# Warm-up matmuls, reordered key products, a later wait for the mix, and second weights split by two engines

## What was changed

TensorE first runs 18 matmuls on a tile of ones. In the start, the products of key block c come ahead of the scores of block c-1. `mix_split` is awaited just before the mix is used, in tile 0. ScalarE casts all of the first up weights before `x_hi`, and casts the second down weights before the second up weights. The low part of the second up weights stays with GpSimd, ahead of the first subtraction of the maxima; that of the second down weights moves to VectorE. ScalarE runs one Exp at the start; memsets, the `one_less` operation and some running maxima change places. The two loads of the second weights change their order.

```diff
--- before.py
+++ after.py
@@ -62,9 +62,12 @@
     SUMS_AT = (5, 6, 7)
     MAX_AT = (11, 12, 13)
 
-    FIRST_EXP_AT = {7: 0, 9: 1, 10: 2, 12: 3, 13: 4, 15: 5}
+    FIRST_EXP_AT = {8: 0, 9: 1, 10: 2, 12: 3, 13: 4, 15: 5}
     FIRST_SUMS_AT = 4
-    W2_HI_AT = {3: 0, 4: 1, 5: 2, 6: 3, 8: 4, 10: 5, 12: 6, 14: 7}
+
+    W2_HI_AT = {0: 4, 1: 5, 2: 6, 3: 7, 4: 0, 5: 1, 6: 2, 7: 3}
+    W2_LO_AT = {3: 0, 4: 1, 5: 2, 6: 3}
+    WARM_UP = 18
     CAST_ON_ACT = (1, 3, 5, 7, 9, 11, 13, 15)
 
     SQ = 32
@@ -188,8 +191,10 @@
         down0_hi_made = sem("down0_hi_made")
         up0_lo_made = sem("up0_lo_made")
         down0_lo_made = sem("down0_lo_made")
-        w2_hi = sem("w2_hi")
-        w2_lo = sem("w2_lo")
+        up1_hi_made = sem("up1_hi_made")
+        up1_lo_made = sem("up1_lo_made")
+        down1_hi_made = sem("down1_hi_made")
+        down1_lo_made = sem("down1_lo_made")
         mix_mul = sem("mix_mul")
         mix_hi_made = sem("mix_hi_made")
         mix_split = sem("mix_split")
@@ -307,8 +312,8 @@
             sp.dma_start(w_in1T_sb, w_in1T).then_inc(w_in[2], DMA)
             sp.dma_start(w_raw[0][:], w_in1).then_inc(w_in[0], DMA)
             sp.wait_ge(pooled_made, KV_CHUNKS)
+            sp.dma_start(w_raw2[:, FF:2 * FF], w_out2).then_inc(w_in[4], DMA)
             sp.dma_start(w_raw2[:, 0:FF], w_in2).then_inc(w_in[3], DMA)
-            sp.dma_start(w_raw2[:, FF:2 * FF], w_out2).then_inc(w_in[4], DMA)
             load_queries(2)
             spread_max(0)
             spread_inverse(0)
@@ -328,6 +333,8 @@
 
         @block.gpsimd
         def _(pool):
+            nc.gpsimd.memset(f32(ones[:]), 1.0).then_inc(ones_made, 1)
+            nc.gpsimd.memset(f32(g_hi[:, 0, :]), 1.0).then_inc(ones_made, 1)
             nc.gpsimd.memset(ident[:], 0.0).then_inc(ident_made, 1)
             pool.wait_ge(ident_made, 1)
             nc.gpsimd.affine_select(out=ident[:], in_=ident[:], compare_op=ALU.not_equal, fill=1.0, base=0,
@@ -378,17 +385,14 @@
                     nc.gpsimd.tensor_tensor(exp_sum[:], (s_sb[:, 0, :] if c == 1 else exp_sum[:]), s_sb[:, c, :],
                                             ALU.add).then_inc(exp_sum_done, 1)
 
-            def second_lo(m):
-                hi, lo = ((up_hi[1], up_lo[1]), (down_hi[1], down_lo[1]))[m]
-                for i in range(PIECES):
-                    pool.wait_ge(w2_hi, m * PIECES + i + 1)
-                    nc.gpsimd.tensor_tensor(lo[:, piece(i)], w_raw2[:, m * FF + i * PIECE:m * FF + (i + 1) * PIECE],
-                                            f32(hi[:, piece(i)]), ALU.subtract).then_inc(w2_lo, 1)
+            def second_up_lo(i):
+                pool.wait_ge(up1_hi_made, i + 1)
+                nc.gpsimd.tensor_tensor(up_lo[1][:, piece(i)], w_raw2[:, piece(i)], f32(up_hi[1][:, piece(i)]),
+                                        ALU.subtract).then_inc(up1_lo_made, 1)
 
             nc.gpsimd.memset(warm[:], 0.0).then_inc(warm_made, 1)
             nc.gpsimd.memset(lines_max[:], 0.0).then_inc(lines_cleared, 1)
             nc.gpsimd.memset(lines_inv[:], 0.0).then_inc(lines_cleared, 1)
-            nc.gpsimd.memset(f32(ones[:]), 1.0).then_inc(ones_made, 1)
             keys_values_lo(0)
             pool.wait_ge(q_hi_made, 1)
             nc.gpsimd.tensor_tensor(q0_lo[:], q0_raw[:], f32(q0_hi[:]), ALU.subtract).then_inc(q_split, 1)
@@ -407,10 +411,10 @@
             for i in range(PIECES):
                 first_up_lo(i)
 
+            for i in range(PIECES):
+                second_up_lo(i)
             subtract_max(0)
-            second_lo(0)
             queries_lo(2)
-            second_lo(1)
             sum_exponentials(0)
             with pool.Fori(1, TILES - 2) as t:
                 subtract_max(t)
@@ -508,8 +512,8 @@
             def second_hi(i):
                 m, j = divmod(i, PIECES)
                 act.wait_ge(w_in[3 + m], DMA)
-                nc.scalar.copy((up_hi, down_hi)[m][1][:, piece(j)],
-                               w_raw2[:, i * PIECE:(i + 1) * PIECE]).then_inc(w2_hi, 1)
+                nc.scalar.copy((up_hi, down_hi)[m][1][:, piece(j)], w_raw2[:, i * PIECE:(i + 1) * PIECE]).then_inc(
+                    (up1_hi_made, down1_hi_made)[m], 1)
 
             def tile(t, attend, score):
                 exp_at = FIRST_EXP_AT if first(t) else EXP_AT
@@ -538,6 +542,7 @@
                     act.wait_ge(out_stored, t * DMA)
                 nc.scalar.copy(out_sb[:], ps_y2[:]).then_inc(out_made, 1)
 
+            nc.scalar.activation(warm_out[:], warm[:], ACT.Exp)
             for c in range(KC):
                 keys_values_hi(c)
                 if c == 0:
@@ -552,20 +557,19 @@
                     first_exponentials_hi(c - 1)
                 if c == KC - 2:
                     first_up_hi(0)
+            for i in range(1, PIECES):
+                first_up_hi(i)
+            first_down_hi(0)
             attended_hi(0)
-            first_down_hi(0)
+            first_down_hi(1)
             scores_to_sbuf(0, KC - 1)
             act.wait_ge(mix_mul, 1)
             nc.scalar.copy(mix_hi[:], mix_ps).then_inc(mix_hi_made, 1)
-            relu_hi(0, 0)
-            first_up_hi(1)
-            first_down_hi(1)
-            relu_hi(0, 1)
-            first_up_hi(2)
-            first_down_hi(2)
-            relu_hi(0, 2)
-            first_up_hi(3)
-            first_down_hi(3)
+            for f in range(LAG):
+                relu_hi(0, f)
+                if f < 2:
+                    first_down_hi(2 + f)
+                second_hi(W2_HI_AT[f])
             tile(0, True, True)
             with act.Fori(1, TILES - 2) as t:
                 tile(t, True, True)
@@ -687,6 +691,11 @@
                 nc.vector.tensor_tensor(down_lo[0][:, piece(i)], w_raw[1][:, piece(i)], f32(down_hi[0][:, piece(i)]),
                                         ALU.subtract).then_inc(down0_lo_made, 1)
 
+            def second_down_lo(i):
+                dve.wait_ge(down1_hi_made, i + 1)
+                nc.vector.tensor_tensor(down_lo[1][:, piece(i)], w_raw2[:, FF + i * PIECE:FF + (i + 1) * PIECE],
+                                        f32(down_hi[1][:, piece(i)]), ALU.subtract).then_inc(down1_lo_made, 1)
+
             def relu_lo(t, f):
                 dve.wait_ge(act_done, t * UPS + (f + 1))
                 nc.vector.scalar_tensor_tensor(g_lo[:, f % RING, :], ps_h[:, f % RING, :], 0.0,
@@ -718,6 +727,8 @@
             def tile(t, attend, score):
                 for f in range(LAG, CH):
                     relu_lo(t, f)
+                    if first(t) and f in W2_LO_AT:
+                        second_down_lo(W2_LO_AT[f])
                     if first(t) and f == FIRST_SUMS_AT:
                         first_down_lo(PIECES - 1)
                         first_inverse()
@@ -743,8 +754,6 @@
                     for f in range(LAG):
                         relu_lo(t + 1, f)
 
-            dve.wait_ge(alpha_in, DMA)
-            nc.vector.tensor_scalar(one_less[:], alpha_sb[:], -1.0, 1.0, ALU.mult, ALU.add).then_inc(alpha_made, 1)
             first_max_at = {7: 1, 9: 2, 11: 3}
             for c in range(KV_CHUNKS):
                 dve.wait_ge(kv_in[c % KV_RING], DMA * (c // KV_RING + 1))
@@ -755,10 +764,14 @@
                 if c == 2:
                     dve.wait_ge(q0_in, DMA)
                     nc.vector.tensor_copy(q0_hi[:], q0_raw[:]).then_inc(q_hi_made, 1)
-                if c == 6:
+                    dve.wait_ge(alpha_in, DMA)
+                    nc.vector.tensor_scalar(one_less[:], alpha_sb[:], -1.0, 1.0, ALU.mult, ALU.add).then_inc(alpha_made, 1)
+                if c == 5:
                     queries_hi(0)
-                if c == 9:
+                if c == 8:
                     chunk_max(0, 1)
+                if c == 10:
+                    chunk_max(0, 2)
             last_keys_lo()
             first_chunk_max(KC - 2)
             first_chunk_max(KC - 1)
@@ -770,14 +783,13 @@
                 if c < KC:
                     nc.vector.tensor_tensor(banks0[c], banks0[c], max_row0[:], ALU.subtract).then_inc(diff0_done, 1)
             dve.wait_ge(lines_cleared, 2)
-            chunk_max(0, 2)
+            chunk_max(0, 3)
+            chunk_max(0, 4)
             attended_lo(0)
-            chunk_max(0, 3)
 
             dve.wait_ge(sums0_made, 1)
             first_sums_turned()
             first_down_lo(0)
-            chunk_max(0, 4)
             relu_lo(0, 0)
             chunk_max(0, 5)
             dve.wait_ge(mix_hi_made, 1)
@@ -873,7 +885,7 @@
             def up(t, m, f):
                 src_hi, src_lo = ((x_hi, x_lo), (y_hi, y_lo))[m]
                 if first(t) and f % (CH // PIECES) == 0:
-                    pe.wait_ge((up0_lo_made, w2_lo)[m], f // (CH // PIECES) + 1)
+                    pe.wait_ge((up0_lo_made, up1_lo_made)[m], f // (CH // PIECES) + 1)
                 if f == 0:
                     pe.wait_ge((x_hi_made, y_hi_made)[m], t + 1)
```

(16 more changed lines are left out.)

## The program it belongs to

```python
# q (1, 12288, 128), kv (1, 384, 32, 128), w_sr (128, 128)
kv_pool = kv.reshape(B, H // 4, 4, W // 4, 4, C).mean(axis=(2, 4))   # 768 keys
k = v = kv_pool.reshape(B, -1, C) @ w_sr
s = (q @ k.transpose(0, 2, 1)) / np.sqrt(C)
s = s - s.max(-1, keepdims=True)
a = np.exp(s)
x = (a / (a.sum(-1, keepdims=True) + 1e-09)) @ v
h = x @ w_in                                  # 128 -> 2048
x = (np.maximum(h, 0.0) + alpha * np.minimum(h, 0.0)) @ w_out
h = x @ moe2_w_in                             # 128 -> 2048
out = (h * (1.0 / (1.0 + np.exp(-1.702 * h)))) @ moe2_w_out
```

## Baseline

| | before |
|---|---|
| median of 3 runs | 1316.33 us (1314.33 to 1317.95) |
| profiled execution | 1315.72 us |
| its span | 1313.9 us |
| PE busy | 1282.6 us (98%) |
| DVE busy | 987.4 us (75%) |
| ACT busy | 906.9 us (69%) |
| POOL busy | 411.3 us (31%) |
| chain that ended last | PE 94%, DVE 3%, ACT 1%, DMA 1% |

### Profiler output for the unedited kernel

One profiled execution on the slowest core, in us unless ns is written; L12 is line 12 of the kernel. 1 busy time (PEld: TensorE's weight loads), 2 busy tenths in 40 slices (PEclk: granted clock), 3 DMA queues, 4 the chain that ended last, 5 costly groups with the idle time before them and its releaser, 6 DMA issues.

```text
span 1313.9 us, 19605 instructions
## 1 busy us (share of the span) xinstructions
PE 1282.6 (98%) x5624; PEld 1051.7 (80%) x5624; DVE 987.4 (75%) x1742; ACT 906.9 (69%) x1571; POOL 411.3 (31%) x318
## 2 busy tenths in 40 slices
PE   4899999999999999999999999999999999999998
PEld 3677888888888888888888888888888888888886
DVE  5788868778778687787786777877867778778765
ACT  2676767777677777777767777677677776776765
POOL 2493152240431522404315225043152250440400
PEclk9999999999999999999999999999999999999999
DMA  8100000010010000000100000001000000000000
GB/s 322 63 19 33 10 24 24 8 32 16 16 32 8 24 24 10 30 18 14 32 8 24 24 13 28 24 8 32 8 24 24 15 25 24 8 24 8 17 17 8
DMA packets 17935, 36.81 MB, mean 28 GB/s; under 512 B 3456, under 2 KB 3584, under 8 KB 17280
## 3 DMA queue, kind: packets, MB, share of 16 engines
q1 hardware_dynamic: 17632, 36.54, 8.6%
q10 hardware_dynamic: 288, 0.07, 0.0%
HBM read 30.22 MB, written 6.39 MB: 28 GB/s over the span
## 4 chain that ended last, share of the span: by engine, by line
PE 94%; DVE 3%; ACT 1%; DMA 1%; POOL 0%; issue 0%; ACTq 0%
PE ps_y L801 14%; PE ps_y L805 14%; PE ps_y L802 13%; PE ps_h L801 13%; PE ps_h L805 13%; PE ps_h L802 13%; PE ps_x L805 2%; PE ps_x L801 2%; PE ps_x L802 2%; PE ps_s L801 2%; PE ps_s L805 2%; PE ps_s L802 2%; DVE g_lo L702 1%; DVE g_hi L700 0%; DMA alpha_sb<-alpha 0%; DVE running_max L608 0%
## 5 line engine op out<-in xcount | busy, mean ns | idle before, releaser
L692 DVE SCALAR_TENSOR_TENSOR g_lo<-ps_h,g_hi 128x512 fp32r<-128x512 f32 x384 | 262.3, 689 | 190.5 <-ACT g_hi L494 185.4
L366 POOL TENSOR_TENSOR s_sb<-s_sb,max_sb 128x512 f32<-128x512 f32 x138 | 178.5, 1330 | 683.6 <-DMA max_sb<-max_row 683.6
L498 ACT ACTIVATE g_full<-ps_h 128x512 f32<-128x512 f32 x384 | 229.8, 599 | 190.0 <-PE ps_h L805 179.4
L494 ACT ACTIVATE g_hi<-ps_h 128x512 fp32r<-128x512 f32 x384 | 226.2, 596 | 146.8 <-PE ps_h L805 146.3
L805 PE MATMUL ps_y<-g_lo,down_hi 128*128 128x512 f32 x768 | 299.8, 390 | 0.6 <-DVE g_lo L702 0.6
L801 PE MATMUL ps_y<-g_hi,down_hi 128*128 128x512 f32 x768 | 299.4, 390 | 0.6 <-DVE g_hi L700 0.5
L802 PE MATMUL ps_y<-g_hi,down_lo 128*128 128x512 f32 x768 | 299.0, 389 | 0.0
L702 DVE TENSOR_TENSOR g_lo<-g_full,g_hi 128x512 fp32r<-128x512 f32 x384 | 267.0, 701 | 42.2 <-ACT g_hi L502 35.6
L805 PEld LDWEIGHTS ps_y<-g_lo,down_hi 128*128 128x128 f32 x768 | 144.3, 188 | 32.7 <-DVE g_lo L702 2.8
L801 PEld LDWEIGHTS ps_y<-g_hi,down_hi 128*128 128x128 f32 x768 | 144.3, 188 | 31.5 <-issue 0.9
L378 POOL TENSOR_TENSOR exp_sum<-exp_sum,s_sb 128x512 f32<-128x512 f32 x92 | 140.5, 1527 | 89.6 <-ACT s_sb L475 88.9
(11 more groups left out here) (162 smaller groups left out, 1706.7 us busy)
## 6 DMA issues: line engine op xcount, KB each, us to landing
kv_raw<-kvT SPq DMA_DIRECT2D x12, 512.0 KB, 5.1
inv_sb<-inv_row SPq DMA_DIRECT2D x24, 256.0 KB, 3.1
outT<-out_sb SPq DMA_DIRECT2D x24, 256.0 KB, 2.0
q_raw<-qT SPq DMA_DIRECT2D x23, 256.0 KB, 2.7
max_sb<-max_row SPq DMA_DIRECT2D x23, 256.0 KB, 3.1
w_raw<-w_out SPq DMA_DIRECT2D x1, 1024.0 KB, 8.4
g_full<-w_in1T SPq DMA_DIRECT2D x1, 1024.0 KB, 10.4
w_raw<-w_in SPq DMA_DIRECT2D x1, 1024.0 KB, 12.4
```

What stands on the lines that cost most here:

```text
L366: nc.gpsimd.tensor_tensor(s_sb[:, c, :], s_sb[:, c, :], max_sb[:], ALU.subtract).then_inc(diff_done, 1)
L494: nc.scalar.activation(g_hi[:, f % RING, :], ps_h[:, f % RING, :], ACT.Relu).then_inc(act_done, 1)
L498: nc.scalar.activation(g_full[:, f % RING, :], ps_h[:, f % RING, :], ACT.Gelu_apprx_sigmoid).then_inc(act_done, 1)
L692: nc.vector.scalar_tensor_tensor(g_lo[:, f % RING, :], ps_h[:, f % RING, :], 0.0, f32(g_hi[:, f % RING, :]), ALU.max, ALU.subtract).then_i ...
```

## A guess before measuring

Only stretches of the first 110 us change, with the loads finally bounding the start's last pooling. Gains of 5, 0.5, 2 and 2.5 us less two costs of about 1 us sum to 8 us: 1308.3 us, range 1303.5 to 1313.0.

## On the chip

The kernel now needs 0.57% less time.

The changed kernel takes 1307.88 us (median of 5 runs, 1307.64 to 1308.14). The kernel before took 1314.33 us beside it (median of 5, 1314.06 to 1317.95). The medians differ by 6.5 us. The ratio of the means is 0.9943, with a 95% interval of 0.9929 to 0.9958: faster by 0.57%, about 7.5 us. The spans of the two profiled executions differ by 7.8 us (1313.9 and 1306.1 us). The profiled execution of the kernel before took 1315.72 us, 1.4 us more than this median, so marks from one trace of each kernel leave room for a difference of that size.

The account below looks back on a forecast made before the run.

Parts of the forecast that it names:

- The start: Key blocks before tile 0: issuing the next block's products first removes most TensorE waits for k_lo, 5.1 us; gain 5 us.
- The 18 matmuls: Start, before the first pooled keys: cost nothing; whether they keep TensorE at its faster pitch is open; gain 0.5 us.
- The wait for the mix: Ahead of tile 0: TensorE's 2.0 us wait for mix_lo goes, perhaps the reduced clock of 0.93 too; gain 2 us in all.
- The casts ahead of x_hi: Before tile 0: three casts of the first weights put ahead of x_hi cost about 1 us.
- The second weights: Tile 0: moving GpSimd's subtractions gives 2.5 us back; last score subtractions wait for GpSimd, VectorE slowed, cost about 1 us.

## Review

### Why the prediction was right, and where its terms were not

The prediction said 1308.3 us, and 1307.88 us was measured, inside the range of 1303.5 to 1313.0. It forecast a gain of 8 us from 1316.33 us; beside the changed kernel the kernel before took 1314.33 us, and the gain was 6.5 us by the medians and 7.8 us by the traces. That the sum came so close is partly luck: errors of its terms cancelled.

**The main cause.** The time fell chiefly because the start of the kernel, up to ScalarE's copy of the row of tile 0's maxima, became 5.3 us shorter (39.17 to 33.86 us). The rest, 2.8 us, lies between the first `up` matmul of tile 0 and the division that ends the first part of tile 1 (87.0 to 84.2 us); this stretch is called the way below.

**The start: 5 us forecast, 5.3 measured, by half another way.** The prediction gave all of it to TensorE's four waits of 1.25 us for the low part of the keys, which issuing the next block's products first was to remove. With the old order put back alone, those waits came back with 5.3 us in all, but the maxima were copied only 2.8 us later. The new order mostly put other waits in their place: TensorE now waits 3.4 us for the low part of the second tile's queries and 5.2 us for the pooling, and its waits up to that copy are 11.0 us where they are 12.0 us with the old order. The other 2.0 us are its own matmuls, which came back to a pitch of 0.23 us earlier (busy 22.7 and not 24.7 us). The other half of the start was not in the prediction at all. With VectorE's wait for alpha ahead of the first pooling and ScalarE's table load of 1.28 us at its first use put back, the maxima were copied 2.3 us later. In the trace of the kernel before, both stand on the chain that ended last: the alpha transfer until 6.2 us, and the table load at 10.07 us. Each of these figures comes from one trace, and the mark scatters by 1.2 us among kernels with the same start; the medians, 2.5 and 3.0 us longer, say the same.

The Trainium skill (ScalarE: Activation LUTs, section What ACT_TABLE_LOAD costs) gives about 1283 ns for the load, the same for every set; this case's traces agree, with 1.28 us. It gives a further drain of about 1380 ns for a switch. With the table load put back at its first use, the scaling of the keys starts at 11.27 us, right behind the load's end at 11.26 us, so that no drain after the load is seen at this first use.

**The 18 matmuls: 0.5 us forecast, 0.1 us in the trace.** They did bring the pitch of a 512-column matmul from 0.43 to 0.23 us, but TensorE then idled 3.1 us before the second block of keys, and from about 12 to 21 us it ran at 0.43 us again, at a granted clock of 0.58 from 10 to 20 us. Without them it came back to 0.23 us at the same time, and the maxima were copied 0.1 us later; the medians leave room for up to about 1 us.

**The wait for the mix: 2 us forecast, none measured.** This is the step that failed most plainly. TensorE waited 2.0 us for the low part of the mix before the change, but the wait was not what set the end of the stretch: there the chain of work that ended last runs through VectorE from 51.2 to 62.2 us, past the wait. With the wait put back alone in the changed kernel TensorE idled 0.9 us, and the way stayed at 84.2 us. VectorE is over 97% busy from 50 to 70 us of the changed kernel and sets the pace, so an idle of TensorE, and a granted clock of 0.83 as well, is made up for at the next wait. With the old split of the second weights, which takes that work off VectorE, the wait was not tried.

**The casts ahead of x_hi: 1 us of cost forecast, 1.4 us of gain measured.** The prediction counted three casts; four moved, three of the up weights and one of the down weights. From the copy of the maxima to the cast of x_hi it takes 11.44 us, with the casts early or late: with them late ScalarE had stood idle for 2.8 us before x_hi. With the casts put back alone the way became 1.4 us longer. Most of it is one running maximum of VectorE, which took 1.78 us beside GpSimd's subtractions for these weights and 0.68 us where early casts had let GpSimd finish them first.

**The second weights: 2.5 us forecast back and 1 us of cost, 4.2 and 3.3 measured.** The direction was right and both sizes were too small. With the old split put back alone, the stretch from the division of tile 0 to that of tile 1 was 4.2 us longer and the one from the first `up` to the division of tile 0 was 3.3 us shorter, a net of 0.9 us for the change against 1.5 forecast. The window of 90 to 100 us that the prediction read for GpSimd's weight subtractions holds its additions of the exponentials; the subtractions had ended at 89.3 us, and delayed the additions. The cost was undersized because the work put on VectorE runs beside GpSimd's on the other half: a `down_lo` takes up to 1.18 us there, one of the first weights 1.76 us, and 0.67 us alone. TensorE then waits 2.1 us for the low part of one relu.

The Trainium skill (SBUF — State Buffer, section Who interferes with whom) says that a VectorE instruction with two SBUF inputs contends with a GpSimd instruction that reads SBUF, and that the order of issue decides who is blocked. The traces agree on the first: 1.69 and 1.76 us against 0.69 us for a subtraction with both inputs in SBUF, and no change for one that reads PSUM and SBUF (0.64 us).

**The sum.** Undone singly, the parts cost 2.8, 2.3, 1.4, 0.9, 0.1 and 0 us, 7.5 in all, against 8.1 us of lead at tile 1's division. The missing 0.6 us is less than the scatter of the start's marks; it may also lie in what was not undone alone, such as the order of VectorE's maxima, or in parts that stand in for one another.

### What to carry to other kernels

A wait that an engine shows is worth its length only if no other engine sets the pace of the stretch: read first who is busy all the time there and where the chain that ended last runs, and take the wait as worth nothing if that is another engine. When removing waits in a pipeline of several engines, count the gain only up to the next bound (here the pooling and a query split, 8.6 us of waits where the old order has 8.6 us for the low parts of keys and queries), and look at the first instructions of the chain, where a wait for a transfer that nothing needed yet and a table load stood in the way, worth 2.3 us together. Moving work to another engine pays only by the difference of what it costs at either place, measured beside its new neighbours and not alone, and with what it delays behind it (here GpSimd's additions).

### What was unexpected of the hardware

In the kernel before, the column of the granted clock reads 1.00 from 0 to 30 us, yet a 512-column matmul takes 0.43 us until about 27 us, the pitch of the 1.2 GHz level, and 0.23 us from 28.4 us on, that of 2.4 GHz. In the changed kernel, where TensorE had already reached 0.23 us, the same 0.43 us shows as a granted clock of 0.58 from 10 to 20 us; with only the 18 matmuls left out it reads 1.00 there again, at the same 0.43 us. So in these traces the column tells of a fall but not of a TensorE that has not yet risen; the pitch of the matmuls has to be read beside it. The Trainium skill (TensorE: Matmul & The Clock Gate, section What's actually happening) gives the two levels of 1.2 and 2.4 GHz, and by the pitches of 0.43 and 0.23 us the trace agrees.

From 60 to 70 us a granted clock of 0.83 in one kernel and of 1.00 in another, with VectorE 99.6% busy in both, left the time to the next division the same (30.6 and 30.7 us). Here a lower clock of TensorE was free, as it was not the bottleneck.
